# GpSimd in place of the vector engine for the low part of the second layer's weights

**Trace summary.** The page is one execution under the profiler, slowest core; times in us unless marked ns, Lnnn a source line. Parts: engine busy times, 40 slices in busy tenths (PEclk is TensorE's granted clock), DMA queues, the critical chain, the costliest instruction groups (busy, mean ns, idle before and its releaser), DMA issues.

```text
span 1777.8 us, 35623 instructions
## 1 busy us (share of the span) xinstructions
PE 1596.1 (90%) x12748; PEld 1469.1 (83%) x12748; DVE 1106.5 (62%) x2265; ACT 677.6 (38%) x1322; POOL 472.7 (27%) x441
## 2 busy tenths in 40 slices
PE   2899999997679999999999972699999999989998
PEld 0788889886279999999999972588888897979998
DVE  1464435223666776676677666887777778686751
ACT  0223333211046676676666640223131313131331
POOL 1121211100044434434434410305050413222252
PEclk7899999776589999999999985799999999999999
DMA  8667754655034444444444420111111111212210
GB/s 228 199 191 224 234 174 118 173 169 188 25 85 142 132 124 136 136 131 125 142 130 121 141 72 29 49 49 59 49 59 51 56 59 49 67 41 75 79 59 30
DMA packets 117286, 195.51 MB, mean 110 GB/s; under 512 B 16141, under 2 KB 94478, under 8 KB 113142
## 3 DMA queue, kind: packets, MB, share of 16 engines
q1 hardware_dynamic: 96134, 142.36, 25.1%
q0 software_dynamic: 21056, 51.80, 10.6%
HBM read 139.92 MB, written 54.19 MB: 109 GB/s over the span
## 4 chain that ended last, share of the span: by engine, by line
PE 76%; DVE 17%; DMA 3%; issue 2%; SPq 1%; ACT 0%; POOLq 0%; POOL 0%; DVEq 0%
PE ps L1173 15%; PE ps L1154 15%; PE ps L1250 10%; PE ps L1236 6%; PE ps L1017 6%; DVE region_b L599 3%; PE ps L1213 3%; PE ps L1041 3%; PE ps L1192 2%; DVE hidden_low L1755 2%; PE ps L1089 2%; PE ps L1027 2%; PE ps L1002 2%; PE ps L991 2%; PE ps L1062 2%
## 5 line engine op out<-in xcount | busy, mean ns | idle before, releaser
L945 POOL DMA_INDIRECT region_a<-rows_mixed,rows_of_tile_now x92 | 137.8, 1498 | 377.3 <-DVE rows_of_tile_now L1680 267.7
L960 POOL DMA_INDIRECT region_b<-rows_after_moe,rows_of_expert x80 | 97.3, 1217 | 501.5 <-DVE rows_of_expert L701 479.6
L1173 PE MATMUL ps<-tile_w_high,tile_hidden_high 128*128 128x264 f32 x736 | 212.9, 289 | 0.0
L1154 PE MATMUL ps<-tile_x_high,tile_w_high 128*128 128x256 f32 x736 | 209.4, 285 | 2.0 <-issue 2.0
L1154 PE MATMUL ps<-tile_x_low,tile_w_high 128*128 128x256 f32 x736 | 209.4, 284 | 0.0
L1154 PE MATMUL ps<-tile_x_high,tile_w_low 128*128 128x256 f32 x736 | 209.3, 284 | 0.0
L1173 PE MATMUL ps<-tile_w_low,tile_hidden_high 128*128 128x264 f32 x736 | 209.0, 284 | 0.0
L1173 PE MATMUL ps<-tile_w_high,tile_hidden_low 128*128 128x264 f32 x736 | 208.8, 284 | 0.0
L1250 PE MATMUL ps<-expert_w_high,hidden_high 128*128 128x256 f32 (+1 forms) x640 | 190.5, 298 | 0.0
L1697 DVE TENSOR_TENSOR tile_w_low<-region_a,tile_w_high 128x1024 fp32r<-128x1024 f32 x92 | 114.0, 1240 | 119.3 <-ACT tile_w_high L1381 118.9
L1250 PE MATMUL ps<-expert_w_low,hidden_high 128*128 128x256 f32 (+1 forms) x640 | 184.5, 288 | 0.0
(11 more groups left out here) (231 smaller groups left out, 3970.8 us busy)
## 6 DMA issues: line engine op xcount, KB each, us to landing
region_a<-in_moe_w SPq DMA_DIRECT2D x46, 1024.0 KB, 5.4
region_c<-in_moe_w SPq DMA_DIRECT2D x16, 1024.0 KB, 6.3
rows_after_moe<-region_a SPq DMA_DIRECT2D x46, 260.0 KB, 2.4
region_b<-stage_out SPq DMA_DIRECT2D x80, 128.0 KB, 3.0
stage_out<-region_a POOLq DMA_DIRECT2D x80, 128.0 KB, 3.4
region_a<-in_moe_w POOLq DMA_DIRECT2D x8, 1024.0 KB, 7.0
region_b<-in_moe_w SPq DMA_DIRECT2D x8, 1024.0 KB, 11.9
stage_out<-region_b SPq DMA_DIRECT2D x24, 320.0 KB
```

The costliest lines, as they stand in the source:

```text
L945: pool.indirect_dma_start(xs[:, s, :], None, rows1, bass.IndirectOffsetOnAxis(ap=idx_now[:, s:s + 1], axis=0), bounds_check=TP * GC, oob_i ...
L960: pool.indirect_dma_start(xg[0:m, q, :], None, rows2, bass.IndirectOffsetOnAxis(ap=list_i[0:m, q:q + 1], axis=0), bounds_check=NT * P - 1, ...
L1154: last = pe.matmul(ps[:, 1 + f // 2, f % 2 * TR:(f % 2 + 1) * TR], w[:, k, f * P:(f + 1) * P], x[:, k, :], start=(n == 0), stop=(n == len( ...
L1173: last = pe.matmul(ps[:, 5 + s, 0:DG], h[:, f, s * P:(s + 1) * P], w[:, f, :], start=(f + n == 0), stop=(f == KF - 1 and n == 2))
```

**Old kernel.**

| What | Value |
|---|---|
| Time, median of three runs (lowest to highest) | 1788.2 us (1784.63 to 1793.49) |
| Time of the profiled execution | 1779.8 us |
| Its span | 1777.8 us |
| TensorE busy | 1596.1 us (90%) |
| DVE busy | 1106.5 us (62%) |
| ScalarE busy | 677.6 us (38%) |
| GpSimd busy | 472.7 us (27%) |
| Low part of the second weights, L1766, DVE | 16 times, 1203 to 1227 ns, in 1158.7 to 1732.8 us |
| Indirect store of result rows, L968, GpSimd | 80 times, mean 1044 ns |
| GpSimd memset of 128 x 4096 f32, L913 | once, 3511 ns |

**Computes.**

```python
def _moe2_ref(x, w_gate, w1, w2):
    N, D = x.shape            # 9984, 256
    E = w_gate.shape[1]       # 8
    cap = N // E              # 1248
    logits = x @ w_gate
    ...                       # assigned[tok] = e: greedy by falling score, cap tokens per expert
    for e in range(E):
        mask = assigned == e
        h = np.maximum(x[mask] @ w1[e], 0.0)      # w1[e]: 256 x 1024
        out[mask] = h @ w2[e]                     # w2[e]: 1024 x 256
    return out
```

**Modification.** GpSimd makes both halves of the low part, each as soon as ScalarE has the high half. In GpSimd's queue the work for expert k stands behind the stores of expert k - 1 and ahead of the gather for expert k + 1. DVE's two calls in each expert are taken out.

```diff
-W2_LOW = [4, 6]
...
+            def w2_low(k):
+                for half in range(2):
+                    ks = slice(half * KF // 2, (half + 1) * KF // 2)
+                    pool.wait_ge(s_w2h, 2 * k + half + 1)
+                    pool.tensor_tensor(w2l[:, ks, :], w2raw[:, ks, :], w2h[:, ks, :].bitcast(F32), ALU.subtract
+                                       ).then_inc(s_w2l, 1)
+
             pool.wait_ge(s_yst, 16 * T1)
             gather(0)
             for k in range(1, E):
+                w2_low(k - 1)
                 gather(k)
                 store(k - 1)
+            w2_low(E - 1)
             store(E - 1)
...
-            def w2_low(k, half):
-                ks = slice(half * KF // 2, (half + 1) * KF // 2)
-                v.wait_ge(s_w2h, 2 * k + half + 1)
-                v.tensor_tensor(w2l[:, ks, :], w2raw[:, ks, :], w2h[:, ks, :].bitcast(F32), ALU.subtract
-                                ).then_inc(s_w2l, 1)
-
...
-                    if r in W2_LOW:
-                        w2_low(k, W2_LOW.index(r))
...
-                if n in W2_AFTER:
-                    w2_low(k, W2_AFTER.index(n))
```

**Outcome.** New time over old: 1.0111, so slower.

The changed kernel took 1805.82 us (median of 9 runs, 1796.81 to 1810.66) against 1785.81 us (9 runs) of the kernel before: a ratio of 1.0111, 95% interval 1.0090 to 1.0131. It is 20 us slower. The profiled execution has a span of 1806.7 us, against 1777.8 us.

What follows compares the result with a forecast made beforehand. DVE was taken to set the pace in six experts' search halves: 2.26 us saved per expert against holds of d - 0.65 and d - 1.57, balance +0.1 to +0.8, 1 to 5 us slower in all; forecast 1789 us, range 1773 to 1798.

Steps and rivals of the forecast that it cites:

- both halves lay on the path, 13.6 us in all: Search half, first six experts: both low halves of the second weights lie on DVE's chain, 1.13 us each; 13.6 us saved.
- the hold works in this direction too: A GpSimd subtraction under way holds DVE's next two-SBUF-input instruction, the fold's step; rival, nothing held: 1774.6 us, about one in three.
- The length of the subtraction, 2.3 us: GpSimd's subtraction for one half: an estimate between 0.88 us for one pass and 2.63 us for two reads and a write.
- When the second subtraction starts against DVE's step, 1.57 us ahead of it: GpSimd can start at 1330.62 us, the fold's two-input step comes 1.57 us later; DVE is held for d - 1.57.
- +0.1 with its middle estimate: Balance per expert of DVE's two holds against 2.26 us saved, for a subtraction of 2.3 us: +0.1 us.
- a held microsecond costs a microsecond: In the search half, DVE's holds of d - 0.65 and d - 1.57 us were set directly against the 2.26 us saved.
- way to a slower kernel, a subtraction of 3.3 us: Strongest slower case: a 3.3 us subtraction holds DVE 4.4 us per expert against 2.26 saved, 1801 us; slower had chance 0.16.

**Why the prediction was wrong.**

It said 1789 us (1773 to 1798), no change; the kernel became 1.1% slower, 1805.8 us. **The main cause of the outcome: GpSimd's subtraction (2.35 us) holds DVE's next instruction with two SBUF inputs until it ends, twice in each of six searches, and that stops TensorE for 1.7 to 2.0 us, behind which TensorE works for some 3 us at half clock.** With the same delay made by DVE alone, and GpSimd only filling the buffer, the kernel took 1804.2 us; with the fill and no delay, 1763.7 us. What of the outcome is hold and what is clock is read from the stretch of the six searches (from the first to the last list of an expert's token rows, in one profiled execution of each kernel): 23.7 us longer, of which 17.2 us are TensorE's longer busy time for the same matmuls (mean clock 0.93 in place of 0.96) and 6.5 us its standing.

- **That both halves lay on the path, 13.6 us in all: right.** With GpSimd filling a constant in place of subtracting, the stretch was 14.2 us shorter; in the changed kernel itself TensorE's waits for the count behind the compare fell from 18.2 to 4.3 us.
- **That the hold works in this direction too: right.** It had been inferred from one GpSimd store that took 1.78 us while a DVE compare ran, against a mean of 1.04; ten stores of the kernel before end 0.84 to 0.85 us after a compare in this way. In the changed kernel the held DVE step ends 0.02 us after the subtraction, and cutting the subtraction into eight pieces cuts the hold to at most 0.31 us at a time. The Trainium skill ("SBUF — State Buffer", who interferes with whom) states that a DVE instruction with two SBUF inputs contends with a GpSimd instruction that reads SBUF and not with one that only writes it. The trace agrees on both: 1.80 and 2.01 us for the held step under the subtraction, 0.154 us in the mean under the fill.
- **The length of the subtraction, 2.3 us: right** (2.35 us median).
- **When the second subtraction starts against DVE's step, 1.57 us ahead of it: wrong.** That gap was read from the kernel before, where DVE was still late by the first half's 1.13 us; ScalarE, which makes the second high half, was not. With the fill, where nothing is held, ScalarE's two halves start 11.00 us apart, as before (11.01 us), and the gap is already 0.44 us (1321.34 to 1321.78). After the change ScalarE's half ends at 1349.27 us and the step starts at 1349.71 us, 0.44 us later: 1.57 less 1.13. So the second hold was 1.86 us and not 2.3 - 1.57 = 0.73. The sum of the holds became 3.51 us in place of 2.38 per search, against 2.26 saved: +1.25 us, 7.5 us in six searches, where the prediction had +0.1 with its middle estimate of the subtraction (2.3 us). TensorE stood 6.5 us longer.
- **That a held microsecond costs a microsecond: wrong, and this is the larger error.** The prediction had no term for TensorE. The held step stands ahead of the small matmul that TensorE's queue waits at, so TensorE stops with hidden tiles still to do; its next matmuls run at 0.50 of full clock, with 12 of them in 3.68 and 4.06 us in place of 2.27. In the stretch TensorE is busy 17.2 us longer, with what the low clock in the result halves gained and lost counted in. DVE's own subtraction had stood behind that point. The test of the place: 1.60 us of DVE work put ahead of the held step, twice in each search, with GpSimd only filling, cost 38.6 us of the stretch, and put a few steps later 19.7 us.

The prediction's way to a slower kernel, a subtraction of 3.3 us, was not what happened; 7.5 us of hold and 17.2 us of clock make 24.7, against 23.7 measured in the stretch; the medians lie 20.0 us apart. What stays open is what makes the clock fall behind a stop: in the searches it was at 0.50 after 29 of 30 stops of 1.72 to 1.95 us and after none of 18 stops of 1.09 to 1.22 us, but in the result half of the kernel before after 5 of 7 stops of only 0.9 us, and no run varied the length by itself. The Trainium skill ("TensorE: Matmul & The Clock Gate", part 1) gives two states of the clock, 1.2 and 2.4 GHz; the windows agree with 0.50 behind the stops and 1.00 ahead of them.

**What to carry to other kernels.**

Before work is moved from DVE to GpSimd, look up which DVE instructions with two SBUF inputs run while it is under way: the one that came first here waited for the end of GpSimd's instruction, and a tiny step on the path is then as dear as what is left of it. If the work must go there, try to cut it: in 8 pieces the same subtraction took GpSimd twice as long (4.7 us a half, 1.3 us of it behind a compare of DVE) and the kernel was 0.36% faster than before in place of 1.11% slower. And when a wait is priced, see what stops behind it in TensorE's queue: 1.6 us of DVE work cost about twice as much ahead of the matmul that TensorE waits at than a few steps later, and times read from the kernel before must be shifted by what the change itself removes from one engine and not from the others.

**What the runs showed of the hardware that was not expected.**

- A DVE instruction that is held is recorded as longer, not as started later: 15 x 8 elements, 0.15 us by itself, stand in the trace with 1.80 and 2.01 us. An instruction whose longest is thirteen times its median (2.010 against 0.155 us) is the mark to look for.
- Waits of TensorE of 1.74 and 1.95 us, with the clock at 1.00 ahead of them, were followed by some 3 us at 0.50 although TensorE was busy all through that time. Stops of 1.09 to 1.22 us in the searches were not followed by it, some of 0.9 us in the result halves were.
- A GpSimd subtraction of 128 x 128 elements took 461 ns in the median and one of 128 x 1024 2.35 us: eight times the elements for five times the time. The mean of the small ones is 588 ns, because 12 of 128 started under a DVE compare with two SBUF inputs and took 1.80 to 1.82 us.
- How many result halves held a low-clock stretch changed with what was done in the search halves: 5 of 7 in the kernel before and with GpSimd only filling, 6 of 7 in the changed kernel, 1 of 7 when 1.57 us of DVE work were added twice in each search behind the small matmul's release. Why was not tried.
